# Attention and two MLP layers on one core: every other query in a tile, the accumulator form for small VectorE work, and another order at the border of the layers

## The chip, the cores and the metric

The kernel runs on one core of a Trainium2 chip. The metric is device time in microseconds (us); lower is better. The engines are TensorE (PE), VectorE (DVE), ScalarE (ACT), GpSimd (POOL) and SyncE (SP), which issues most of the DMAs. Each engine works through its own queue in order, and semaphores hold the queues together.

## The reference

```python
# attention: batch 2, 12 heads, 448 queries, head size 64, all float32
scores = matmul(q, k.T) / sqrt(64)
scores = cap * tanh(scores / cap)
scores = scores - max(scores, axis=-1)
attn = exp(scores)
attn = attn / (sum(attn, axis=-1) + 1e-09)
x = matmul(attn, v)                  # -> x: 896 tokens x 768
# first MLP: 768 -> 2048 -> 768
h = x @ moe_w_in
g = where(h > 0, h, exp(minimum(h, 0)) - 1)
x = g @ moe_w_out
# second MLP, the same sizes
h = x @ moe2_w_in
out = maximum(0.01 * h, h) @ moe2_w_out
```

## The kernel before

**Precision.** A float32 operand is split into a rounded part (hi) and the rest (lo), both of the type fp32r that TensorE takes at full rate. A product is three matmuls: hi x hi, hi x lo, lo x hi. So each operand needs a rounding and a subtraction on some engine first.

**Attention.** 24 heads, each in two halves, make 48 steps; `STEPS` is 55, since the work is pipelined. A half is two tiles of 112 queries. In step s, TensorE transposes the probabilities of half s-2 (eight transposes of 112x112), makes the scores of half s+1 (four matmuls) and multiplies by v (`values`: six matmuls of heads 0 to 7, called direct, in every step; from head 8 on eight matmuls in every odd step). ScalarE does the tanh (L589), two exp (L599) and the hi part of the transposed probabilities, p_hi (L608). VectorE does two maxima (L753, a tensor_scalar with an accumulator), p_lo (L760), and in every odd step `invert`: row_den = row_sum + eps (L768, 112x4 elements) and its reciprocal. The sums of a head's rows are four numbers per partition; SP stores the inverses to DRAM (`store_inv`) and loads them back, broadcast over partitions (`load_inv`), as inv_all. For direct heads VectorE then scales the values by inv_all (`scale_o`, L781), which TensorE's values of the head two further on wait for; for the others it adds the two halves of the result (L791, L793), and GpSimd scales (L547). GpSimd splits k, q, v and x. In before, position p*4+t of inv_all belongs to query t*112+p, so a reader of inv_all in the order of the queries steps over four elements.

**Weights of the first layer in the attention.** From step 24 on TensorE also works on the first layer's hidden units. Three weight chunks (128x768) are rounded on VectorE in steps 12, 16 and 20 (`w_high`, L803), and GpSimd subtracts.

**The MLP layers.** Both use Strassen-Winograd products, named p1 to p7, in the order p1, p5, p6, p3, p7, p2, p4; four of them (`SUMS`) need sums of weight blocks, s_sum (`weight_sum`, L874). `second(l)` is the second matmul of layer l, in 28 items n of 18 matmuls each; `blocks` is the first matmul of layer two, as products (i, p) of nine matmuls each for block i. The order begins (0,p3) (0,p7) (0,p1) (0,p5) (0,p6) (1,p1) (1,p5) (1,p6) (1,p3) (1,p7) (0,p2) (0,p4). Its operands are sums of results of layer one: `x_sum` makes them (L893), `x_high` on ScalarE rounds them (L650), `x_low` on VectorE subtracts (L889). `add_to(0, "p4", ...)` is the last result of layer one, y21, which p2 and p4 need. A product's result is taken out of its PSUM bank by `block_keep` (p1, L662), `block_add` (L934 to L947) and, behind ScalarE's `leak` (L670), `block_hidden` (L952). There are eight banks: product (1, p3) takes the bank of (0, p3) and waits for its block_hidden, (1, p7) that of (0, p7). `g_low` (L833) is the lo part of the second matmul's other operand, `second_sum` (L823) a sum for it, `weight_low` (L878) the lo part of weights. A weight row goes into a ring of four buffers, w_raw, loaded by SP.

## Time and profile before

| | |
|---|---|
| median of 3 runs | 583.68 us (581.99 to 586.25) |
| the profiled execution | 583.11 us, span 581.3 us |
| granted TensorE clock, mean | 0.997 |
| busy: PE, DVE, ACT, POOL | 558.3, 476.8, 353.8, 281.9 us |
| instructions | 8583 |
| DMA moved | 67.07 MB |

The span is the time from the first instruction to the last. Busy time of an engine is the sum of its instructions' durations, with overlaps counted once; matmuls are pipelined, so a busy TensorE is not one at its peak. The profile also gives the time in order for each engine, with the idle time in front of an instruction and the engine and line that ended it, and the durations of one line's instructions.

### The profile page before, as it was taken

The page shows a single profiled execution, that of the slowest core. Times are in us where ns is not written, and L with a number is a line of the kernel's source. Part 1 is how long each engine was busy: PE and PEld are TensorE (multiplying, and loading weights), DVE is VectorE, ACT ScalarE, POOL GpSimd, SP SyncE. Part 2 cuts the span into 40 slices and gives each one's busy share as a digit, 9 for nine tenths or more (in the row PEclk, how much of TensorE's full clock was granted, in tenths as well). Part 3 has the DMA queues.
Part 4 walks back from the last instruction along what each step waited for, and adds up shares of the span by engine and source line. Part 5 has one row for each costly group of instructions (what it writes and reads, how often), then busy time and mean ns, then how long its engine had stood idle before and what let it go on. Part 6 is the DMA issues. An engine that isn't in the chain of part 4 may idle for free. (4 is left out here: it accounts for less than half of the span.)

```text
span 581.3 us, 8583 instructions
## 1 busy us (share of the span) xinstructions
PE 558.3 (96%) x2908; PEld 500.5 (86%) x2908; DVE 476.8 (82%) x731; ACT 353.8 (61%) x606; POOL 281.9 (48%) x273
## 2 busy tenths in 40 slices
PE   6999889899999999999999999979999999999997
PEld 5777678788898999999999999969999997999997
DVE  5899999988897223787998998789999878999881
ACT  6999888999997355654644455355445445554440
POOL 6779998899976566553000001587567530000000
PEclk9999899999999999999999999999999999999999
DMA  6444455454332333334643432031112325446241
GB/s 173 106 138 124 123 133 154 126 133 134 104 87 65 96 105 111 110 110 131 227 156 122 152 109 82 1 109 55 55 55 70 93 84 188 141 133 216 83 162 56
DMA packets 34172, 67.07 MB, mean 115 GB/s; under 512 B 6864, under 2 KB 18768, under 8 KB 34128
## 3 DMA queue, kind: packets, MB, share of 16 engines
q1 hardware_dynamic: 33984, 66.28, 37.9%
q8 instruction: 24, 0.39, 0.3%
q14 instruction: 20, 0.16, 0.1%
q10 hardware_dynamic: 144, 0.23, 0.1%
HBM read 63.70 MB, written 2.80 MB: 114 GB/s over the span
## 5 line engine op out<-in xcount | busy, mean ns | idle before, releaser
L557 POOL TENSOR_TENSOR w_lo<-w_raw,w_hi 128x768 fp32r<-128x768 f32 (+1 forms) x62 | 105.7, 1706 | 57.4 <-ACT w_hi L619 56.9
L557 POOL TENSOR_TENSOR w_lo<-s_sum,w_hi 128x384 fp32r<-128x384 f32 x32 | 37.8, 1196 | 119.1 <-ACT w_hi L619 119.1
L619 ACT ACTIVATE w_hi<-s_sum 128x768 fp32r<-128x768 f32 (+1 forms) x64 | 43.4, 684 | 78.0 <-DVE s_sum L874 54.9
L619 ACT ACTIVATE w_hi<-w_raw 128x768 fp32r<-128x768 f32 (+1 forms) x77 | 56.5, 736 | 31.1 <-PE o_ps L1116 15.7
L599 ACT ACTIVATE soft<-soft,neg_max 112x448 f32<-112x448 f32 x96 | 63.3, 667 | 5.1 <-DVE soft L753 5.0
L753 DVE TENSOR_SCALAR_CACHE_REDUCE soft<-soft,neg_abs 112x448 f32<-112x448 f32 x96 | 60.6, 668 | 1.9 <-ACT soft L589 1.6
L760 DVE TENSOR_TENSOR p_lo<-probs_t,p_hi 112x896 fp32r<-112x896 f32 x37 | 40.2, 1088 | 11.7 <-ACT p_hi L608 11.5
L1114 PE MATMUL mlp_ps<-x_hi,w_hi 128*128 128x448 f32 x132 | 49.2, 373 | 0.4 <-issue 0.4
L1116 PE MATMUL mlp_ps<-x_hi,w_lo 128*128 128x448 f32 x132 | 48.2, 365 | 0.0
L1115 PE MATMUL mlp_ps<-x_lo,w_hi 128*128 128x448 f32 x132 | 48.2, 365 | 0.0
L589 ACT ACTIVATE soft<-scores 112x896 f32<-112x896 f32 x47 | 43.2, 919 | 7.5 <-PE scores L1075 7.5
L1074 PE MATMUL scores<-k_hi,q_stack 128*112 128x448 f32 x94 | 37.5, 399 | 4.1 <-ACT soft L589 2.6
L1088 PEld LDWEIGHTS probs_t<-ident,soft 112*112 112x112 f32 x296 | 30.0, 133 | 12.3 <-issue 6.8
L1088 PE MATMUL probs_t<-ident,soft 112*112 112x112 f32 x296 | 34.7, 260 | 5.7 <-DVE p_lo L760 4.9
L608 ACT ACTIVATE p_hi<-probs_t 112x896 fp32r<-112x896 f32 x37 | 33.7, 912 | 7.0 <-PE probs_t L1088 7.0
L1075 PE MATMUL scores<-k_lo,q_stack 128*112 128x448 f32 x94 | 34.9, 371 | 0.0
L798 DVE SCALAR_TENSOR_TENSOR b<-act_g,mlp_ps 128x448 f32<-128x448 f32 x22 | 13.6, 618 | 25.9 <-ACT act_g L628 25.8
L874 DVE TENSOR_TENSOR s_sum<-w_raw 128x768 f32<-128x768 f32 (+1 forms) x32 | 28.6, 895 | 5.0 <-issue 2.7
L878 DVE TENSOR_TENSOR w_lo<-s_sum,w_hi 128x768 fp32r<-128x768 f32 x32 | 30.4, 951 | 1.3 <-ACT w_hi L619 1.3
L833 DVE TENSOR_TENSOR g_first<-b,g_first 128x896 fp32r<-128x896 f32 x24 | 30.0, 1249 | 0.8 <-ACT g_first L638 0.8
L833 DVE TENSOR_TENSOR g_last<-b,g_last 128x896 fp32r<-128x896 f32 x24 | 27.9, 1161 | 2.2 <-ACT g_last L638 2.2
L1114 PEld LDWEIGHTS mlp_ps<-x_hi,w_hi 128*128 128x128 f32 x132 | 24.8, 188 | 2.7 <-issue 0.8
(236 smaller groups left out, 1749.4 us busy)
## 6 DMA issues: line engine op xcount, KB each, us to landing
w_raw<-w_units SPq DMA_DIRECT2D x120, 384.0 KB, 3.1
q_raw<-qT SPq DMA_DIRECT2D x24, 224.0 KB, 2.8
k_raw<-kT SPq DMA_DIRECT2D x23, 224.0 KB, 2.6
v_raw<-v_rows SPq DMA_DIRECT2D x24, 112.0 KB, 3.0
inv_all<-inv_rows SPq DMA_DIRECT2D x24, 112.0 KB, 3.2
y_t<-y_out SPq DMA_DIRECT2D x12, 224.0 KB, 2.8
inv_rows<-row_inv SPq DMA_DIRECT2D x24, 1.8 KB, 2.9
k_raw<-kT ACTq DMA_DIRECT2D x1, 224.0 KB, 3.3
```

What stands on the lines that cost most here:

```text
L557: pool.tensor_tensor(w_part(w_lo, n), w_source(n), f32(w_part(w_hi, n)), ALU.subtract).then_inc(w_lo_pool, 1)
L589: nc.scalar.activation(soft[0:QT, k % SOFT, :, :], scores_of(k)[0:QT, :, 0:SEQ], ACT.Tanh, scale=scale_reg).then_inc(tanh_done, 1)
L599: nc.scalar.activation(soft[0:QT, b, t, :], soft[0:QT, b, t, :], ACT.Exp, bias=neg_max[:, c, t:t + 1], scale=-1.0, accum_out=row_sum[:, h ...
L619: nc.scalar.activation(w_part(w_hi, n), w_source(n), ACT.Copy).then_inc(w_hi_done, 1)
L753: nc.vector.tensor_scalar(soft[0:QT, b, t, :], soft[0:QT, b, t, :], neg_abs[0:QT, 0:1], BIG, ALU.mult, ALU.min, accum_out=neg_max[:, c, t: ...
L760: nc.vector.tensor_tensor(p_lo[:, h % 2, :, cols].rearrange("p (a b) q -> p a b q", a=2), probs_of(k)[0:QT, :, 0:SEQ].rearrange("p a (b q) ...
L833: nc.vector.tensor_tensor(parts[:, 2:4, :], g_source(l, n)[0], f32(parts[:, 0:2, :]), ALU.subtract).then_inc(g_split, 1)
L1074: nc.tensor.matmul(dst[0:QT, t, 0:SEQ], q_stack[:, b, rows], k_hi[:, b, :], start=True, stop=False)
L1088: last = nc.tensor.transpose(probs_of(k)[0:QT, c // 2, col:col + QT], soft[0:QT, k % SOFT, t, c * QT:(c + 1) * QT], ident[:, :])
L1114: nc.tensor.matmul(dst, w_hi[:, r, blk], hi, start=start, stop=False)
L1115: nc.tensor.matmul(dst, w_hi[:, r, blk], lo, start=False, stop=False)
L1116: return nc.tensor.matmul(dst, w_lo[:, r, blk], hi, start=False, stop=stop)
```

## The change

1. `qT` is laid out by the host so that of 224 queries of a half the first tile holds the even and the second the odd ones (`by_tile`). The transposes write their 112 columns with a step of two, so that probabilities, values and inverses stand in natural order. `store_inv` writes two pieces of two numbers per partition in place of one of four, and `scale_o` and GpSimd's scaling read inv_all without a step.
2. row_den is made with `accum_out` into an unused tile (`unread`), and so are the three weight roundings on VectorE, in place of a copy.
3. At the border, the weight sums of block 1 move forward on VectorE; `x_low("p2")` moves in front of block_add(0, p6), and the x_sum behind it moves behind block_hidden(0, p7); on ScalarE `x_high("p2")` moves behind block_keep(0).
4. In `second(1)` the weight sum of item 5 moves behind g_low of item 4.

```diff
+        unread = sb("unread", [P, 2 + AHEAD])
...
-                sp.dma_start(inv_rows[h, :].rearrange("(p t) -> p t", t=NQ), row_inv[:, h % 2, :]
-                             ).then_inc(inv_stored[h % 2], 16)
+                sp.dma_start(inv_rows[h, :].rearrange("(a p t) -> p a t", a=2, t=2),
+                             row_inv[:, h % 2, :].rearrange("p (a t) -> p a t", a=2)).then_inc(inv_stored[h % 2], 16)
...
-                    rows = x_raw[:, b, :].rearrange("r (t p) -> r t p", t=NQ)
-                    pool.tensor_tensor(rows, rows, inv_all[:, b, :].rearrange("r (p t) -> r t p", t=NQ), ALU.mult
-                                       ).then_inc(x_scaled, 1)
+                    pool.tensor_tensor(x_raw[:, b, :], x_raw[:, b, :], inv_all[:, b, :], ALU.mult).then_inc(x_scaled, 1)
...
             x_high("p6")
-            x_high("p2")
             w_high(GEMM1 + 6)
...
+                if i == 0 and p == "p1":
+                    x_high("p2")
...
-                nc.vector.tensor_scalar(row_den[:, h % 2, :], row_sum[:, h % 2, :], EPS, 1.0, ALU.add, ALU.mult
-                                        ).then_inc(den_done, 1)
+                nc.vector.tensor_scalar(row_den[:, h % 2, :], row_sum[:, h % 2, :], EPS, 0.0, ALU.add, ALU.add,
+                                        accum_out=unread[0:QT, h % 2:h % 2 + 1]).then_inc(den_done, 1)
...
-                nc.vector.tensor_tensor(x_raw[rows, m % 2, :].rearrange("r (t p) -> r t p", t=NQ),
-                                        o_bank(h)[0:HD, :].rearrange("r (t p) -> r t p", t=NQ),
-                                        inv_all[0:HD, h % 2, :].rearrange("r (p t) -> r t p", t=NQ), ALU.mult
+                nc.vector.tensor_tensor(x_raw[rows, m % 2, :], o_bank(h)[0:HD, :], inv_all[0:HD, h % 2, :], ALU.mult
                                         ).then_inc(o_read, 1)
...
-                nc.vector.tensor_copy(w_part(w_hi, n), w_source(n)).then_inc(w_hi_dve, 1)
+                nc.vector.tensor_scalar(w_part(w_hi, n), w_source(n), 1.0, 0.0, ALU.mult, ALU.add, accum_out=unread[:, 2 + n:3 + n]
+                                        ).then_inc(w_hi_dve, 1)
...
+                    late = l == 1 and n == PQ
+                    if n + 1 < FULL2 and GEMM2[l] + n + 1 in SUM_ITEMS and not late:
                         weight_sum(GEMM2[l] + n + 1)
...
                     g_low(l, n)
+                    if late:
+                        weight_sum(GEMM2[l] + n + 1)
...
+            weight_sum(GEMM1 + BLOCK_AT[1, "p5"])
+            weight_sum(GEMM1 + BLOCK_AT[1, "p6"])
             x_low("p1")
...
+                if i == 0 and p == "p6":
+                    x_low("p2")
                 if p == "p6":
                     block_add(i, "p6")
                 if i == 0 and p == "p6":
                     block_add(0, "p3")
-                    x_low("p2")
+                    block_add(0, "p7")
                     block_hidden(0, "p3")
-                    block_add(0, "p7")
+                    block_hidden(0, "p7")
                     dve.wait_ge(xc_split, X_GROUPS.index("p2") + 1)
                     x_sum(y21, y21, y11, ALU.subtract)
-                    block_hidden(0, "p7")
...
-                        col = (c % 2) * 2 * QT + t * QT
-                        last = nc.tensor.transpose(probs_of(k)[0:QT, c // 2, col:col + QT],
+                        col = (c % 2) * 2 * QT + t
+                        last = nc.tensor.transpose(probs_of(k)[0:QT, c // 2, col:col + 2 * QT - 1:2],
                                                    soft[0:QT, k % SOFT, t, c * QT:(c + 1) * QT], ident[:, :])
...
+def by_tile(t):
+
+    return np.ascontiguousarray(t.reshape(NHEAD, P, 2, QT, 2).transpose(0, 1, 2, 4, 3)).reshape(NHEAD, P, SEQ)
```

VectorE's queue at the border, before, from the sums for block 0 to block_hidden(0, p7). L874 is a weight sum, L889 x_low, L893 x_sum, L885 add_to, L934 to L943 block_add, L952 block_hidden; u_even, u_odd and block_u are kept parts of a block, u_first is y21.

```order
L874 TENSOR_TENSOR s_sum<-w_raw 128x384
L889 TENSOR_TENSOR p_lo<-y,p_hi 128x1344
L893 TENSOR_TENSOR y<-y 128x1344
L889 TENSOR_TENSOR p_lo<-y,p_hi 128x1344
L893 TENSOR_TENSOR y<-y 128x1344
L889 TENSOR_TENSOR p_lo<-y,p_hi 128x1344
L885 TENSOR_TENSOR u_first<-u_first,probs_t 128x448
L885 TENSOR_TENSOR u_first<-u_first,mlp_ps 128x448
L885 TENSOR_TENSOR u_first<-u_first,probs_t 128x448
L874 TENSOR_TENSOR s_sum<-w_raw 128x384
L874 TENSOR_TENSOR s_sum<-s_sum,w_raw 128x384
L874 TENSOR_TENSOR s_sum<-w_raw,s_sum 128x384
```

The same place of the changed kernel, from the last sum for block 0 on (x2: it and the first for block 1).

```order
L874 TENSOR_TENSOR s_sum<-w_raw 128x384 x2
L874 TENSOR_TENSOR s_sum<-s_sum,w_raw 128x384
L889 TENSOR_TENSOR p_lo<-y,p_hi 128x1344
L893 TENSOR_TENSOR y<-y 128x1344
L874 TENSOR_TENSOR s_sum<-w_raw,s_sum 128x384
L889 TENSOR_TENSOR p_lo<-y,p_hi 128x1344
L893 TENSOR_TENSOR y<-y 128x1344
L874 TENSOR_TENSOR s_sum<-w_raw 128x384
L889 TENSOR_TENSOR p_lo<-y,p_hi 128x1344
```

The four sums of block 1 have moved from behind the three adds of y21 to before and between the x_lows.

A little further on in VectorE's queue, before, from block_add(0, p6) to block_hidden(0, p7):

```order
L934 TENSOR_TENSOR u_even<-p_even,scores 128x448
L936 TENSOR_TENSOR block_u<-u_even,scores 128x448
L939 TENSOR_TENSOR o_ps<-block_u,o_ps 128x448
L889 TENSOR_TENSOR p_lo<-u_first,p_hi 128x1344
L952 TENSOR_TENSOR b<-act_g,o_ps 128x448
L941 TENSOR_TENSOR u_even<-u_even,o_ps 128x448
L943 TENSOR_TENSOR o_ps<-block_u,o_ps 128x448
L893 TENSOR_TENSOR u_first<-u_first,y 128x1344
L952 TENSOR_TENSOR b<-act_g,o_ps 128x448
```

And in the changed kernel, whose lines 938 to 947 are the block_adds and 956 is block_hidden:

```order
L889 TENSOR_TENSOR p_lo<-u_first,p_hi 128x1344
L938 TENSOR_TENSOR u_even<-p_even,scores 128x448
L940 TENSOR_TENSOR block_u<-u_even,scores 128x448
L943 TENSOR_TENSOR o_ps<-block_u,o_ps 128x448
L945 TENSOR_TENSOR u_even<-u_even,o_ps 128x448
L947 TENSOR_TENSOR o_ps<-block_u,o_ps 128x448
L956 TENSOR_TENSOR b<-act_g,o_ps 128x448 x2
L893 TENSOR_TENSOR u_first<-u_first,y 128x1344
```

x_low(p2) stands in front of the adds, the two block_hidden (x2) follow them directly, and the x_sum is behind both.

VectorE at the start of `second(1)`, before, from g_low of item 3 to g_low of item 4:

```order
L833 TENSOR_TENSOR g_last<-b,g_last 128x896
L874 TENSOR_TENSOR s_sum<-w_raw 128x768
L823 TENSOR_TENSOR b<-b 128x896
L878 TENSOR_TENSOR w_lo<-s_sum,w_hi 128x768
L833 TENSOR_TENSOR g_last<-t_second,g_last 128x896
```

And changed, from the same g_low on:

```order
L833 TENSOR_TENSOR g_last<-b,g_last 128x896
L823 TENSOR_TENSOR b<-b 128x896
L878 TENSOR_TENSOR w_lo<-s_sum,w_hi 128x768
L833 TENSOR_TENSOR g_last<-t_second,g_last 128x896
L874 TENSOR_TENSOR s_sum<-w_raw 128x768 x2
```

The weight sum of item 5 has moved behind g_low of item 4, next to that of item 6 (x2).

## Rows read from the trace of the kernel before

**Rows 1.** Busy us (x instructions) by stretch, then clock, DMA share, GB/s.

```profile
core 0: us, PE busy (x) PEld busy (x) DVE busy (x) ACT busy (x) POOL busy (x), PEclk, DMA share, GB/s
60.00:120.00 60.00, 53.30 (x310) 45.57 (x308) 56.17 (x116) 51.93 (x103) 54.41 (x64) 0.97 0.50 133
240.00:300.00 60.00, 60.00 (x298) 55.60 (x297) 53.91 (x51) 34.03 (x49) 17.19 (x9) 1.00 0.47 152
```

**Rows 2.** ScalarE in time, tanh of steps 8, 9, 24: start, duration, instruction.

```profile
28.02 0.95 ACT L589 ACTIVATE soft<-scores 112x896 f32<-112x896 f32 x1
...
30.92 0.97 ACT L589 ACTIVATE soft<-scores 112x896 f32<-112x896 f32 x1
...
80.07 0.90 ACT L589 ACTIVATE soft<-scores 112x896 f32<-112x896 f32 x1
```

**Rows 3.** VectorE in order of time, steps 19 and 23.

```profile
60.64 1.07 DVE L768 TENSOR_SCALAR row_den<-row_sum 112x4 f32<-112x4 f32 x1
...
61.95 0.95 DVE L781 TENSOR_TENSOR x_raw<-o_ps,inv_all 64x448 f32<-64x448 f32 x1
...
74.52 0.84 DVE L768 TENSOR_SCALAR row_den<-row_sum 112x4 f32<-112x4 f32 x1
```

**Rows 4.** TensorE in order of time; in brackets, idle before and who ended it.

```profile
49.15 0.39 PE L1102 MATMUL o_ps<-p_hi,v_both 112*64 112x448 f32 x1 [0.99 <-DVE x_raw L781]
...
63.04 0.38 PE L1102 MATMUL o_ps<-p_hi,v_both 112*64 112x448 f32 x1 [2.22 <-DVE x_raw L781]
...
77.34 0.43 PE L1074 MATMUL scores<-k_hi,q_stack 128*112 128x448 f32 x1 [0.73 <-ACT soft L589]
```

**Rows 5.** Five lines of VectorE: duration ns min/median/max, first and last start.

```profile
L768 DVE TENSOR_SCALAR row_den<-row_sum x24: 153/426/1521, 17.6 to 186.9; 112x4 f32<-112x4 f32 x24
...
L803 DVE CAST w_hi<-w_raw x3: 552/930/1494, 44.4 to 71.6; 128x768 fp32r<-128x768 f32 x3
...
L753 DVE TENSOR_SCALAR_CACHE_REDUCE soft<-soft,neg_abs x96: 648/672/680, 8.0 to 178.0; 112x448 f32<-112x448 f32 x96
L753 DVE DVE_READ_ACCUMULATOR soft<-soft,neg_abs x96: 70/82/86, 8.6 to 178.6; 112x1 f32 x96
...
L793 DVE TENSOR_TENSOR x_raw<-x_raw,o_ps x16: 611/619/626, 79.6 to 193.9; 64x448 f32<-64x448 f32 x16
```

**Rows 6.** Two lines of GpSimd, durations; then GpSimd in order of time.

```profile
L552 POOL TENSOR_TENSOR x_lo<-x_raw,x_hi x12: 1152/1160/2564, 41.7 to 202.6; 128x448 fp32r<-128x448 f32 x12
...
L520 POOL TENSOR_SCALAR q_stack<-q_raw x23: 560/568/1565, 7.2 to 160.7; 128x448 fp32r<-128x448 f32 x23
...
74.19 1.14 POOL L526 TENSOR_TENSOR q_stack<-q_raw,q_stack 64x448 fp32r<-64x448 f32 x1
```

**Rows 7.** The page's DMA issues: out<-in, queue, count, KB each, us to landing.

```profile
inv_rows<-row_inv SPq DMA_DIRECT2D x24, 1.8 KB, 2.9
```

**Rows 8.** TensorE in order of time, transposes and scores.

```profile
59.07 0.93 PE L1088 MATMUL probs_t<-ident,soft 112*112 112x112 f32 x8
...
60.04 0.37 PE L1075 MATMUL scores<-k_lo,q_stack 128*112 128x448 f32 x1
60.25 0.37 PE L1074 MATMUL scores<-k_hi,q_stack 128*112 128x448 f32 x1
```

**Rows 9.** The border: TensorE, VectorE and ScalarE, in order of time.

```profile
379.95 0.44 PE L1114 MATMUL mlp_ps<-p_hi,w_hi 128*128 128x448 f32 x1 [0.86 <-POOL w_lo L557]
384.74 0.47 PE L1114 MATMUL o_ps<-p_hi,w_hi 128*128 128x448 f32 x1 [0.90 <-DVE b L952]
387.98 0.47 PE L1114 MATMUL o_ps<-p_hi,w_hi 128*128 128x448 f32 x1 [1.15 <-DVE b L952]
...
382.09 2.07 DVE L889 TENSOR_TENSOR p_lo<-u_first,p_hi 128x1344 fp32r<-128x1344 f32 x1
...
376.66 1.33 ACT L650 ACTIVATE p_hi<-u_first 128x1344 fp32r<-128x1344 f32 x1 [3.22 <-DVE u_first L885]
```

**Rows 10.** Start of the second layer's second matmul: VectorE, then TensorE.

```profile
486.05 0.96 DVE L874 TENSOR_TENSOR s_sum<-w_raw 128x768 f32<-128x768 f32 x1 [1.92 <-issue]
...
490.03 0.44 PE L1114 MATMUL scores<-g_last,w_hi 128*128 128x448 f32 x1 [0.82 <-DVE g_last L833]
```

More of the change, by code:

```diff
@@ L910, in second @@
                         add_to(l, "p2", y[2], kept_p1[l], y11_done)
-                    if n + 1 < FULL2 and GEMM2[l] + n + 1 in SUM_ITEMS:
+                    late = l == 1 and n == PQ
+                    if n + 1 < FULL2 and GEMM2[l] + n + 1 in SUM_ITEMS and not late:
                         weight_sum(GEMM2[l] + n + 1)
@@ L1004, in _ @@
             x_sum(y12, y12, y11, ALU.subtract)
+            weight_sum(GEMM1 + BLOCK_AT[1, "p3"])
             x_low("p5")
             x_sum(y11, y22, y11, ALU.add)
+            weight_sum(GEMM1 + BLOCK_AT[1, "p7"])
             x_low("p6")
@@ L1009, in _ @@
             add_to(0, "p4", y21, kept_u2[0], y21_done)
-            for p in SUMS:
-                weight_sum(GEMM1 + BLOCK_AT[1, p])
             for q in range(GEMM1 + 1, GEMM2[1] + 1):
                 i, p = BLOCK_SEQ[q - GEMM1 - 1]
+                if i == 0 and p == "p6":
+                    x_low("p2")
                 if p == "p6":
@@ L1249 @@
     arrays = {
-        "qT": twice(q),
+        "qT": by_tile(twice(q)),
         "kT": twice(k),
```

## The prediction, made before the changed kernel ran

> **What bounds the kernel now.** I read the busy time by stretch first [rows 1]. In the MLP (240 to 300 us) TensorE is busy 60.00 of 60 us: nothing on another engine can shorten that part. In the attention stretch from 60 to 120 us TensorE is busy only 53.30 us, with VectorE at 56.17, GpSimd at 54.41 and a granted clock of 0.97. The time is TensorE's work plus its idle time, so the question is which idle time the change removes.
>
> Second view: the starts of the tanh on ScalarE, one for each of the 48 steps [rows 2]. ScalarE's own four pieces of work (tanh, two exp, p_hi) give 2.90 us a step, as between steps 8 and 9. From step 9 (30.92) to step 24 (80.07) there are 15 steps in 49.15 us, where 15 x 2.90 is 43.50: **5.65 us are lost there**. After some 93 us TensorE is full again until about 110, from 110 to 135 ScalarE is full (each step that ends a unit gives it more work, and VectorE waits for it), and from 135 to 180 TensorE is full. So a VectorE saving after 93 us is worth nothing, and one before it is worth up to 5.65 us.
>
> Third view: VectorE in order of time [rows 3]. At 60.64 the sum over 112x4 elements (row_den) takes 1.07 us, then scale_o takes 0.95 us, and TensorE's values wait for scale_o: 2.22 us at 63.04, after 0.99 us at 49.15 [rows 4]. The mean clock of 0.97 over 60 to 120 us is 0.03 x 60 = 1.8 us of full speed lost; the loss lies from 64 to 68 us, at the lower level (1.2 of 2.4 GHz), right behind the wait of 2.22 us.
>
> **Small sums and roundings.** The same 112x4 sum takes from 153 to 1521 ns, median 426; the rounding of a weight chunk (CAST, three of them) 552 to 1494 ns. The maxima (L753), which use an accumulator, run 96 times under the same busy GpSimd in 648 to 680 ns: that form never waits [rows 5]. GpSimd sees the other half of it: x_lo has median 1160 ns and once, just before a CAST, 2564; the rounding of q median 568 and once, before another, 1565 [rows 6]. I conclude that VectorE's plain one-input forms exclude GpSimd, and the accumulator form doesn't.
>
> Cost of the new forms: the sum becomes its fixed part, some 0.16 us, plus an accumulator read of 0.08 (the read's median [rows 5]), 0.24 where 0.16 was its best. At 60.64 it saves 0.83 and at 74.52 0.84 - 0.24 = 0.60 [rows 3]; behind the first rounding it had the median, 0.43, and saves 0.19: 1.6 us of VectorE over the three places that matter. The rounding of 768 elements: 672 ns for 448 elements, and 0.75 to 1.04 ns for each of 320 more, so 0.91 to 1.0 us against a mean of 0.99 now: nothing on the sum, but the spike of 1.49 goes and GpSimd gets back at least 2.4 us (1.4 and 1.0 above).
>
> **Tiles of every other query.** With natural order in inv_all, scale_o no longer reads it with a step of four elements. The nearest row without such a step is the add into x_raw, 64x448 with one PSUM input, 619 ns [rows 5]: 0.95 - 0.62 = 0.33 us saved, for each of 8 heads, all before 77 us. GpSimd's scaling (8 of them, after 89 us) gets shorter too, in stretches that TensorE or ScalarE bound: nothing.
>
> The store of the inverses is now 224 pieces of 8 bytes, not 112 of 16. It lands in 2.9 us now [rows 7]; its price lies between 0 and as much again. Behind it on SP's queue stand the load of inv_all and the v load. The inverse made at 61.74 is first used two heads on, about 12 us later, and its way (store 2.9, load about 3) takes 6 to 7: even doubled the store is covered. I take 0; without that cover it would cost up to 2.9 us for each of the first heads.
>
> The transposes now write every second PSUM column. No row shows TensorE with such an output. Bound from one side: nothing. From the other: a step of four elements costs VectorE 0.33 us over 448 elements, 0.75 ns an element, so 84 ns for 112 columns and 84 x 384 = 32 us for all. Which is nearer? Eight transposes take 0.93 us with the last one's 0.26 us to its end, so (0.93 - 0.26)/7 = 96 ns each, 0.86 ns a column; the matmuls of scores follow each other in 0.21 us for 448 columns, 0.47 ns a column [rows 8]. A transpose writes at about half the rate that the bank takes otherwise, which leaves room for a written word of its own for each column. I take 0 and keep the 32 us as a rival. A gain is excluded: no fewer columns are written.
>
> **Sum for the attention part.** VectorE's work in two direct steps is now, by the rows around 50 us, 2 x 1.20 (maxima) + 2 x 1.01 (p_lo) + row_den and reciprocal 0.5 to 1.3 + scale_o 0.95 = 5.9 to 6.7 us, against 5.80 for ScalarE; afterwards 2 x 1.20 + 2 x 1.01 + 0.5 + 0.65 = 5.6. So it has 0.2 us to spare in two steps, but each of three roundings of 0.95 us in four steps puts it 0.95 - 0.4 = 0.55 us behind. TensorE will thus still wait for scale_o behind a rounding, some 0.4 to 0.5 us in place of 0.99 and 2.22, and the clock should not fall. Of the 5.65 us lost I leave 0.9 for that: 4.75. Behind step 24 TensorE soon has a backlog of its own, and I count nothing more there. **Attention: 4.8 us**, from 2.5 (only the three row_dens and the first scale_os count, 1.6 + 3 x 0.33) to 6.5. What is late next? GpSimd: it finishes q for head 12 at 74.19 + 1.14 = 75.33 [rows 6], 2.0 us before its scores begin at 77.34 [rows 4], gets 2.4 or more back and must be up to 4.8 earlier; that about cancels. Then ScalarE's 2.90 us a step, at which the early part can't be beaten.
>
> **The border between the layers.** TensorE waits three times: 0.86 us for a w_lo of block 1, 0.90 and 1.15 us for block_hidden of (0, p3) and (0, p7) [rows 9], 2.9 us. The first is late because the four sums for block 1 stand behind add_to(0, p4), and w_hi and w_lo behind them. The change puts the sums into the time in which VectorE waits for x_high before each of three x_lows (1.4 to 1.8 us by the timeline), where sums of 0.6 to 0.7 us fit; block 1's last weight row has landed by about 361, when the first of them comes up. So the 0.86 goes. Two products of 1.83 us (nine matmuls of 0.203) on from 379.95 - 0.86, the next one, (1, p3), could begin at 382.75. Its wait is for the chain x_low(p2), block_add of p6, p3, p7, block_hidden(p3). Worked out from rows: y21 is complete when x_high(p2) can start, at 376.66, which takes 1.33 to 378.0, x_low(p2) then 1.6 to 2.1 (2.07 with GpSimd beside it), the five adds and the maximum 6 x about 0.6 = 3.7: 383.5 to 384.0, where it was 384.74. A wait of about 1.0 us is left in place of 2.9. Block_hidden(p7) now follows directly and is not late. The x_sum for p4 moves behind both: it starts 384.1, x_high(p4) and x_low(p4) add 1.6 + 1.3 + 1.8 = 388.8; (0, p4) starts four products of 1.83 after 381.0 plus the wait, at 389.1: just in time. **Border: 1.9 us**, from 0.9 (p4 late by 1) to 2.4.
>
> **The second layer's start.** VectorE idles 1.92 us before the sum at 486.05, because its weights have not landed; behind it in the queue stand second_sum, w_lo and g_low, and TensorE waits 0.82 us for that g_low [rows 10]. With the sum behind g_low, these three run from 484.06 and end at about 487, 2.9 us earlier, and TensorE passes at 489.05 instead of 490.03. The sum itself starts 487 instead of 486; ScalarE's w_hi and g_high from it are needed by TensorE at 492.8, and g_low(5) comes at about 491.6. **1.0 us**, from 0.5 to 1.1.
>
> **Sum:** 4.8 + 1.9 + 1.0 = 7.7 us off. The profiled execution took 583.11 us for a span of 581.3; its own time would become 575.4. It lies 0.6 us under the median of the three runs (583.68), to which I add the same change: 583.68 - 7.7 = **576.0 us**. A measurement of this kernel can tell about 1%, 5.8 us, from no change.
>
> **Rivals.** (1) **Slower: the transposes pay for every second column.** 384 x 84 ns = 32 us; ScalarE's surplus hides at most 0.1 us in each of 16 direct steps and 1.3 us in steps 20 to 23, some 3 us: 583.7 - 7.7 + 29 = 605. It decides against the change from 7.7 + 3 = 10.7 us on all transposes, 28 ns each. For it: no row of such an output; against: the transposes' slow pace [rows 8]. (The Trainium skill, "SBUF — State Buffer", section "Door 1: The DMA port swizzle", notes that "any non-contiguous PSUM access pattern significantly slows down matmuls", since a line of PSUM holds two fp32 values. By it the result would be on this side; but it asks for two hits in a line, and one hit in twice the time could do. No run here shows it yet.) 14%.
> (2) **Only part is kept:** GpSimd (or the q and k loads behind the store) becomes late at head 12, ScalarE's 2.90 holds the rest, and attention gives 2.5; the border gives 0.9. 2.5 + 0.9 + 1.0 = 4.4: 579.3. For it: GpSimd's 54.41 busy us of 60 [rows 1]. 22%.
> (3) **The new forms do not do what they should:** row_den waits as before, since it waits for something else. Then scale_o's 0.33 us (1.5 in all) and the two borders remain: 583.7 - 1.5 - 2.9 = 579.3. The maxima's 680 ns at most speak against it. 6%.
> (4) Forecast: 58%, itself 573.5 to 578.
>
> **Chances.** Under 577.8 (faster by over 1%): nearly all of the forecast and a little of (2): 0.60. Within 1%: the rest of these, and (3), and a few slight transposes costs: 0.27. Slower by over 1%: 0.13, most of (1). The range reaches from 571.5 (attention 6.5, border 2.4, layer start 1.1, and the spread of the runs) to 582, past (2) and (3); only (1) is left out.
>
> **What would show it.** Row_den at most 0.3 us everywhere, roundings alike at 0.9 to 1.0, scale_o at 0.62; x_lo never at 2.5. The clock 1.00 between 60 and 70 us. Tanh of step 24 at 75 to 76, and its step to step 25 still above 3.4. Transposes: 0.93 us for eight; 1.6 would prove rival (1). At the border one wait of about 1 us before an o_ps product and none for w_lo; no wait of TensorE for g_last at the first product of p5. I would be wrong if GpSimd's L526 ended less than half a microsecond before the scores, or if the lost 5.65 us came from another chain than row_den and scale_o.

## The result, and the profile after

The changed kernel takes **595.52 us** (median of 4 runs, 594.68 to 596.68) against 584.33 of the kernel before (4 runs beside it): ratio 1.0193, interval 1.0165 to 1.0222. It is 11 us slower; the forecast was 576.0, and the range ended at 582.

First the page of the changed kernel: its head, the DMA packets, the chain that ended last, and the DMA issues (queue, count, KB each, median us from issue to landing).

```profile
span 592.9 us, 8610 instructions
...
DMA packets 36860, 67.07 MB, mean 113 GB/s; under 512 B 9552, under 2 KB 21456, under 8 KB 36816
...
PE 69%; DVE 10%; DMA 9%; ACT 5%; issue 3%; POOL 2%; SPq 2%; DVEq 0%; ACTq 0%; POOLq 0%
...
q_raw<-qT SPq DMA_DIRECT2D x24, 224.0 KB, 3.9
k_raw<-kT SPq DMA_DIRECT2D x23, 224.0 KB, 4.0
v_raw<-v_rows SPq DMA_DIRECT2D x24, 112.0 KB, 4.2
inv_all<-inv_rows SPq DMA_DIRECT2D x24, 112.0 KB, 4.3
...
inv_rows<-row_inv SPq DMA_DIRECT2D x24, 1.8 KB, 5.2
```

Two things stand out. DMA holds 9% of the chain that ended last, in a kernel whose transfers were meant to be hidden (in kernels 1 and 3 below it holds 1% and 2%). And the last line, the store of the inverses, lands in 5.2 us where [rows 7] had 2.9, for the same 1.8 KB. The packets say what is different about it: 36860 here, 34172 in the kernel before, and the difference of 2688 is 24 stores x 112 more pieces.

The same from the side of the waits, 20 to 110 us of the changed kernel (us in total, times, longest), and below them the waits of SP's queue from 20 to 100:

```profile
DVE x_raw L782 <- DMA inv_all<-inv_rows: 16.2, 8, 3.4
ACT soft L599 <- DVE soft L754: 13.6, 9, 3.6
PE o_ps L1111 <- DVE x_raw L782: 10.3, 6, 2.9
```

```profile
SPq L466 <- DMA inv_rows<-row_inv: 47.0, 10, 6.6
SPq L435 <- POOL k_lo L525: 3.2, 1, 3.2
```

In the kernel before, VectorE never waited for inv_all in that stretch; SP waited 27.6 us for the store to land and 13.3 us for GpSimd to free k's buffer. Now SP spends 47.0 us on the store, all eight scale_o (L782) wait for inv_all, TensorE waits for scale_o and ScalarE's exp for the maxima behind it on VectorE. Behind three of TensorE's waits (they end at 46.78, 71.24 and 88.59 us) the granted clock falls, to a mean of 0.72 in each of the stretches 46 to 52, 70 to 76 and 88 to 94 us. By 0.28 x 18 us, an estimate, that is up to 5 us of full speed, where the kernel before lost 1.7 in the same way. It is part of the loss below, and a consequence of the waits.

The instructions that [rows 3] to [rows 6] priced: duration in ns, min/median/max.

```profile
L769 DVE TENSOR_SCALAR_CACHE_REDUCE row_den<-row_sum x24: 136/146/148, 17.9 to 199.6; 112x4 f32<-112x4 f32 x24
L769 DVE DVE_READ_ACCUMULATOR row_den<-row_sum x24: 73/82/84, 17.9 to 199.7; 112x1 f32 x24
...
L802 DVE TENSOR_SCALAR_CACHE_REDUCE w_hi<-w_raw x3: 933/933/936, 48.8 to 81.0; 128x768 fp32r<-128x768 f32 x3
...
L782 DVE TENSOR_TENSOR x_raw<-o_ps,inv_all x8: 617/618/619, 30.8 to 87.8; 64x448 f32<-64x448 f32 x8
...
L552 POOL TENSOR_TENSOR x_lo<-x_raw,x_hi x12: 1126/1154/1164, 42.7 to 215.1; 128x448 fp32r<-128x448 f32 x12
...
L1097 PE MATMUL probs_t<-ident,soft x296: 257/259/394, 11.1 to 197.3; 112*112 112x112 f32 x148
```

Every part did to its own instruction what was forecast: no row_den over 0.15 us plus the read, roundings at 0.93, scale_o at 0.618 in place of 0.95, no x_lo at 2.5, and transposes at a median of 259 ns, as before. The time went elsewhere.

**How the two traces are compared below.** Each matmul of one kernel is matched with the same one of the kernel before, and the difference of their starts is TensorE's **position** (minus is ahead). The changed kernel: +7.9 us at 60 us, +11.2 at 95, +12.7 from 125 to 375 (all of it in attention), +10.9 at 389 (behind the border's first two waits), +13.2 at 478, +11.7 at 491 (the second layer's start gives 1.4), +11.6 at the end; the spans differ by 592.9 - 581.3 = 11.6. The border of the changed kernel, TensorE in order of time:

```profile
388.35 0.44 PE L1123 MATMUL scores<-p_hi,w_hi 128*128 128x448 f32 x1 [0.21 <-DVE p_lo L889]
...
397.09 0.47 PE L1123 MATMUL o_ps<-p_hi,w_hi 128*128 128x448 f32 x1 [1.08 <-DVE b L956]
...
403.11 0.44 PE L1123 MATMUL scores<-p_hi,w_hi 128*128 128x448 f32 x1 [0.28 <-DVE p_lo L889]
```

This answers to [rows 9]: no wait for w_lo, one of 1.08 us for block_hidden, and two short ones behind x_low that were not foreseen, 0.21 for x_low(p6) and 0.28 for x_low(p4). The three waits of before, 2.91 us, are 1.57 now: **1.3 us** gained, of which a position at 389 us shows 1.76 because the 0.28 comes only after it (and because positions carry the 0.1 us or so of the distances between matmuls, last section). Where [rows 10] had a wait of 0.82 us at the second layer's start, the changed kernel has none from 494 to 506 us.

### The profile page after: what moved, and what is told of

Same layout as the page of the kernel before. It is cut to its first block, busy times and chain, and to the rows that moved or that the text cites. A ratio compares the mean times of both kernels' runs of the same rounds, so it can differ in the third digit from the quotient of the medians.

```text
span 592.9 us, 8610 instructions
## 1 busy us (share of the span) xinstructions
PE 563.6 (95%) x2908; PEld 503.2 (85%) x2908; DVE 468.8 (79%) x758; ACT 353.9 (60%) x606; POOL 275.1 (46%) x273
## 2 busy tenths in 40 slices
DMA packets 36860, 67.07 MB, mean 113 GB/s; under 512 B 9552, under 2 KB 21456, under 8 KB 36816
## 4 chain that ended last, share of the span: by engine, by line
PE 69%; DVE 10%; DMA 9%; ACT 5%; issue 3%; POOL 2%; SPq 2%; DVEq 0%; ACTq 0%; POOLq 0%
PE mlp_ps L1123 7%; PE mlp_ps L1124 7%; PE mlp_ps L1125 7%; PE o_ps L1123 6%; PE o_ps L1125 6%; PE o_ps L1124 6%; DMA inv_rows<-row_inv 5%; PE scores L1123 4%; PE scores L1125 4%; PE scores L1124 4%; PE probs_t L1125 3%; PE probs_t L1124 3%; PE probs_t L1123 3%; DMA inv_all<-inv_rows 3%; PE probs_t L1097 3%
## 5 line engine op out<-in xcount | busy, mean ns | idle before, releaser
L557 POOL TENSOR_TENSOR w_lo<-w_raw,w_hi 128x768 fp32r<-128x768 f32 (+1 forms) x62 | 104.2, 1682 | 56.7 <-ACT w_hi L619 54.1
L761 DVE TENSOR_TENSOR p_lo<-probs_t,p_hi 112x896 fp32r<-112x896 f32 x37 | 40.2, 1087 | 12.5 <-ACT p_hi L608 12.2
L874 DVE TENSOR_TENSOR s_sum<-w_raw 128x768 f32<-128x768 f32 (+1 forms) x32 | 29.3, 920 | 3.5 <-DMA w_raw<-w_units 2.0
```

Source lines behind the costliest of these rows:

```text
L557: pool.tensor_tensor(w_part(w_lo, n), w_source(n), f32(w_part(w_hi, n)), ALU.subtract).then_inc(w_lo_pool, 1)
L761: nc.vector.tensor_tensor(p_lo[:, h % 2, :, cols].rearrange("p (a b) q -> p a b q", a=2), probs_of(k)[0:QT, :, 0:SEQ].rearrange("p a (b q) ...
```

## Why the store was not covered

The prediction let the store grow for nothing, since "the inverse made at 61.74 is first used two heads on, about 12 us later". SP's queue in order of time shows what became of those 12 us. First the kernel before (start, issue time, line, transfer; k, q, store, load of inv_all, v):

```profile
26.67 0.35 SPq L433 DMA_DIRECT2D k_raw<-kT  x1
27.78 0.35 SPq L438 DMA_DIRECT2D q_raw<-qT  x1
28.17 0.43 SPq L447 DMA_DIRECT2D inv_rows<-row_inv  x1
30.81 0.45 SPq L464 DMA_DIRECT2D inv_all<-inv_rows  x1
31.30 1.10 SPq L443 DMA_DIRECT2D v_raw<-v_rows  x1
```

The inverse of head 1 is made on VectorE at 23.57 us. SP is then still waiting for the store of head 0 to land (until 25.21); after that come the load of head 0's inverses, v, and the k and q loads, of which each waits a little for GpSimd to free its buffer. The store of head 1 is issued only at 28.17. The load of inv_all waits for it until 30.81 and takes some 3.2 us more (the page's median there), to about 34.0; scale_o reads at 35.43. Of 11.9 us from the inverse to its use, **4.6 pass before the store is issued**, and the true cover is 1.4 us. The changed kernel, same head:

```profile
27.93 1.05 SPq L435 DMA_DIRECT2D k_raw<-kT  x1
29.02 0.43 SPq L440 DMA_DIRECT2D q_raw<-qT  x1
29.50 0.43 SPq L449 DMA_DIRECT2D inv_rows<-row_inv  x1
33.67 0.45 SPq L466 DMA_DIRECT2D inv_all<-inv_rows  x1
```

Store to load takes 4.17 us in place of 2.64, and inv_all comes 1.13 us too late. What makes it worse from head to head is SP's **round**, the time from one head's store to the next. SP waits for each store to land before it goes on, so a slower store makes the round longer. In the kernel before, the first stores are issued at 22.33, 28.17 and 33.99 us, 5.8 us apart, which is the pace of the two steps of a head (2 x 2.90). In the changed kernel they are issued at 22.62, 29.50, 36.21 and 43.43, 6.7 to 7.2 us apart. SP cannot keep the pace: the time from a head's inverse to its store grows from 4.6 to 5.6, 6.5 and 7.4 us for the first four heads. A fixed cover is used up at about 1 us a head. VectorE, two steps on and later:

```profile
37.39 0.62 DVE L782 TENSOR_TENSOR x_raw<-o_ps,inv_all 64x448 f32<-64x448 f32 x1 [1.13 <-DMA inv_all<-inv_rows]
...
46.01 0.62 DVE L782 TENSOR_TENSOR x_raw<-o_ps,inv_all 64x448 f32<-64x448 f32 x1 [3.02 <-DMA inv_all<-inv_rows]
...
62.21 0.62 DVE L782 TENSOR_TENSOR x_raw<-o_ps,inv_all 64x448 f32<-64x448 f32 x1 [2.92 <-DMA inv_all<-inv_rows]
```

Last line against [rows 4]: row_den is 0.15 us in front of it, as planned, and the 2.22 us that TensorE waited there are 2.71 (at 62.98), for a new reason.

## The experiments

Theory S: the store's 224 pieces of 8 bytes are all of the loss. Rival B: the tiles' layout costs by itself (transposes into every second PSUM column, order of loads). The question of the place on the queue is that of kernel 4; its two answers are named in the expectation there. Ratios are against the kernel before, measured beside each on the same chip: 583.49 us for the first four, 583.7 for the next four, 584.37 for the last four.

**1. The change without the tiles** (store, scale_o, GpSimd's scaling, transposes and q's order as before; accumulators, border, second layer as changed).

> The change without its first part: tiles, transposes, store of the inverses and scale_o as before; accumulator forms and both reordered places kept. Theory S (the store of the inverses in 8-byte pieces lands 2.3 us later, SP stands behind it, scale_o gets inv_all late): the loss goes and the gains of the rest remain, attention 2 to 3.5 us, border 1.9, second layer 1.0, so 577 to 579, DMA landing of the store 2.9 us again, no wait of VectorE for inv_all. Rival A (the accumulator forms shift VectorE and GpSimd so that SP's waits for k and q come closer together): the landing times of k and q stay near 4 us and the kernel stays above 588.

579.3 us (578.74 to 580.58), ratio 0.9924 [0.9893, 0.9954]. No wait for inv_all; position -3.6 from 95 to 375 us; k and q land in 2.9 and 3.1 us, so rival A is out. The parts other than the tiles are together a gain, 4.2 us, a little less than expected.

**2. The tiles alone** (the reverse).

> The first part alone on the kernel before. Theory S: all of the loss and the gain of scale_o, so about 595 to 598, the store landing at about 5 us and VectorE waiting some 14 to 17 us for inv_all. Rival A: the tiles alone cost little, 580 to 586.

601.01 us (598.76 to 602.56), 1.0282 [1.0242, 1.0323]; position +17.9 at 150 us; the store lands in 5.2 us. The loss belongs to the tiles, and the rest of the change makes good some 5 of it. It is larger than the 595 to 598 expected, although VectorE waits only 9.6 us for inv_all from 20 to 110 us and not 14 to 17: the granted clock, 0.988 in the mean, also falls behind TensorE's waits (40 to 44 and 56 to 65 us), and row_den, without its accumulator, takes up to 2.9 us.

**3. The whole change with the store in 112 pieces of 16 bytes**, its four inverses in the tile's order, and the reader takes them in pairs:

```diff
-  sp.dma_start(inv_rows[h, :].rearrange("(a p t) -> p a t", a=2, t=2), row_inv[...].rearrange("p (a t) -> p a t", a=2))
+  sp.dma_start(inv_rows[h, :].rearrange("(p t) -> p t", t=NQ), row_inv[:, h % 2, :])
-  nc.vector.tensor_tensor(x_raw[rows, m % 2, :], o_bank(h)[0:HD, :], inv_all[0:HD, h % 2, :], ALU.mult
+  nc.vector.tensor_tensor(x_raw[...].rearrange("r (a p t) -> r a p t", a=2, t=2), o_bank(h)[...] (same),
+                          inv_all[0:HD, h % 2, :].rearrange("r (p a t) -> r a p t", a=2, t=2), ALU.mult
```

> The change with a store of 112 pieces of 16 bytes again; the inverses then lie as (query pair, half, two) and scale_o and GpSimd's scaling read inv_all in pairs, with a step of four between pairs. Theory S: the store lands at 2.9 us, the wait for inv_all goes, scale_o costs between 0.62 and 0.95 us; 575 to 579. Rival B (the stepped output of the transposes or the new layout of q costs TensorE time): stays above 585.

579.0 us (578.1 to 579.69), 0.9921 [0.9894, 0.9949]; the store lands in 3.1 us. Its waits for the inverses, 20 to 110 us:

```profile
PE o_ps L1115 <- DVE x_raw L784: 1.5, 4, 0.5
DVE x_raw L784 <- DMA inv_all<-inv_rows: 0.7, 1, 0.7
```

16.2 us of waiting have become 0.7 with everything else of the change in place; the reader's pairs are the only other difference. That is theory S, and rival B is out: transposes and q's order are as in the changed kernel.

**4. The whole change, 8-byte pieces, but the store issued ahead of the step's k and q loads.**

```diff
+  if s % 2 == 0 and 0 <= (s - 4) // 2 < NHEAD: store_inv((s - 4) // 2)   # now ahead of load_k, load_q
```

> The change with the store in 8-byte pieces, but issued on SP ahead of the k and q loads of its step instead of behind them. Theory S in its queue form (the store's own waiting behind k and q eats the cover): the store is issued 4 to 5 us earlier, its longer landing is covered, scale_o waits under 1 us in all, 576 to 581. Rival C (the many small packets slow every load by about 1 us wherever the store stands): q and k still land at 3.8 to 4.0 us and half of the loss stays, 585 to 591.

583.19 us (581.32 to 585.78), 1.0006 [0.9984, 1.0028], between the two expectations. The place on the queue gives back 12 of the 16.5 us between the changed kernel and kernel 3. But neither answer holds as it was put. The first store is issued at 18.08 us in place of 22.62, 4.5 us earlier, yet the stores still follow each other 7.0 to 7.2 us apart at first (18.08, 25.25, 32.22, 39.26): the earlier place is a head start for some heads and not a shorter round. TensorE's waits for scale_o come back, 1.10 us until 43.17 and 2.55 until 57.69, and behind the second the clock is at the lower level until some 64 us. The store still lands in 5.3 us, and the k and q loads, now right behind it, in 5.4 and 5.1 (2.6 and 2.8 before); VectorE waits 4.2 us for inv_all. The pieces are slow wherever they stand, and what lies beside them in time is slow too.

**5. The accumulators alone** (row_den and the roundings as in the change's diff, nothing else).

> The kernel before with one part of the change alone: the small sum (row_den) and the roundings of the weight chunks on VectorE get an accumulator; tiles, store, border and second layer as before. Theory F (the accumulator forms free VectorE and GpSimd from each other, and this is all that the attention stretch gains once the store is out of the way): row_den 0.14 us plus a read of 0.08 everywhere, roundings 0.93, and TensorE from step 24 on about 3.6 us earlier than in the kernel before, as in the kernel without the tiles (3.65 us). The time 3.6 us less than before: 579.5 to 580.5, less up to 1 us either way for what the MLP makes of it. Theory G (the 3.65 us came from the three parts together): under 2 us at step 24, 582 to 583.

581.09 us (579.5 to 584.45), 0.9953 [0.9933, 0.9974]. Position -3.45 from 95 to 110 us, as in the kernel without the tiles, then -2.2: behind a wait of 1.82 us its clock fell (see the last section). Theory F holds for the place at step 24; in the time it is only 2.6 us, and the expected 579.5 to 580.5 was missed.

**6. The border alone.**

> The kernel before with the reordered border between the layers alone. If the border's gain is its own (1.7 to 1.8 us of TensorE's position from 375 to 389 us, as in the three kernels that have it so far), TensorE is level with the kernel before until 375 us and 1.8 us ahead at 389, with waits of about 0.2, 1.1 and 0.3 us there in place of 0.86, 0.90 and 1.15; the time 581.5 to 582.5, since the kernels with the border gave a part of the gain back in the second layer at a slightly longer distance from matmul to matmul. If the border pays only where TensorE arrives late or early (by the other parts), its place is under 1 us ahead at 389.

583.77 us, 1.0001 [0.9986, 1.0016]. TensorE goes from +0.45 at 375 us to -1.28 at 389, 1.73 us, as in all kernels that have the border, and to -0.82 at 400. Its waits there are 0.20, 1.22 and 0.17 us, as expected, 1.59 for 2.91 of before. The time missed the expected 581.5 to 582.5: a gain of 1.3 us is below what the runs' spread of 3 us shows.

**7. Tiles alone, store in 112 pieces of 16 bytes.**

> The kernel before with tiles of every other query alone (the transposes write every second PSUM column, the first matrix comes in the new order of queries), but with the store of the inverses as in the kernel before, 112 pieces of 16 bytes; scale_o reads the inverses in pairs with a step of four elements. Theory S (the store's size of piece is all of the price of the tiles): the store lands in about 3 us, no wait of over 0.5 us for inv_all behind step 8, scale_o 0.62 us; VectorE saves 0.33 us for each direct head, 1 to 1.5 us up to step 24; the time 582 to 583.5, 18 us less than with the tiles and 8-byte pieces alone (601.0). Rival B (the layout itself costs something, in transposes or in the order of the loads): over 586.

583.41 us (581.34 to 585.8), 1.0005 [0.9985, 1.0024], against 601.01 for the same tiles with 8-byte pieces. **The size of the piece is worth 17.6 us**, and the layout costs nothing. It gains little by itself too, 0.85 us of position: scale_o is 0.617 us, but the plain rounding (1.50 us at 56.86) and row_den (1.08 us at 60.49) still get in each other's way with GpSimd's work, whose x_lo takes 2.19 us at 55.76, and TensorE waits for GpSimd instead:

```profile
62.83 0.39 PE L1103 MATMUL o_ps<-p_hi,v_both 112*64 112x448 f32 x1 [1.79 <-POOL v_both L537]
```

**8. A dose: the kernel before with the store in 448 pieces of 4 bytes**, same 1.8 KB.

```diff
-  sp.dma_start(inv_rows[h, :].rearrange("(p t) -> p t", t=NQ), row_inv[:, h % 2, :]
+  sp.dma_start(inv_rows[h, :].rearrange("(t p one) -> p t one", t=NQ, one=1), row_inv[...].rearrange("p (t one) -> p t one", one=1)
```

> The kernel before with the store of the inverses in 448 pieces of 4 bytes (in plain order of the queries), nothing else changed but that scale_o and GpSimd's scaling read the inverses without a step. A dose of theory S: 112 pieces of 16 bytes land in 2.9 us and 224 of 8 bytes in 5.2; if the landing goes by the number of pieces, 448 take 9 to 10 us, each direct head waits some 4 to 5 us more than with 224, and the eight direct heads and the clock that falls behind these waits cost a good deal more than the 17.6 us of the tiles alone: 620 to 640 us. If what counted were the order of the elements and not the pieces (rival B), the store would land in about 3 us and the time lie between 581 and 584. If the price were paid by the bytes or once per store, it would land in 5 to 6 us and the time lie at 598 to 605.

**701.72 us**, 1.2044 [1.2003, 1.2084]. Its DMA issues and packets:

```profile
DMA packets 42236, 67.07 MB, mean 96 GB/s; under 512 B 14928, under 2 KB 26832, under 8 KB 42192
...
q_raw<-qT SPq DMA_DIRECT2D x24, 224.0 KB, 5.0
k_raw<-kT SPq DMA_DIRECT2D x23, 224.0 KB, 4.4
...
inv_rows<-row_inv SPq DMA_DIRECT2D x24, 1.8 KB, 10.2
```

The landing came close to the 9 to 10 us expected: 2.9, 5.2 and 10.2 us for 112, 224 and 448 pieces of the same bytes, 2.3 us for the first 112 more and 5.0 for the next 224, **some 21 ns a piece**. It follows the number of pieces; neither the order of the elements nor the bytes explain it. (The Trainium skill, "DMA: Bandwidth & Descriptors", section "Why a DMA increments its semaphore by 16 and not by 1", states that one descriptor moves one contiguous run of the last dimension; the packet counts, +112 and +336 a store, agree.) The time missed the expected 620 to 640 by far. I had counted the eight direct heads only, but with 10.2 us the store is the longest thing on SP's queue for all 24 heads: VectorE's reciprocal waits 86.2 us for the store before last, and GpSimd's scaling 73.9 for inv_all. The 24 stores are issued from 22.30 to 303.50 us, 12.2 us apart in the mean, where before it is 22.33 to 190.70, 7.3 us apart: 113 of the 118 us are this longer round, and TensorE's clock at 0.932 in the mean is a part of them.

```profile
L772 DVE RECIPROCAL row_inv<-row_den 112x4 f32<-112x4 f32 x24 | 4.3, 178 | 86.2 <-DMA inv_rows<-row_inv 86.2
...
L547 POOL TENSOR_TENSOR x_raw<-x_raw,inv_all 128x448 f32<-128x448 f32 x8 | 9.2, 1147 | 85.2 <-DMA inv_all<-inv_rows 73.9
```

**9. Kernel 3 with the store issued first as well.**

> The whole change, but the store of the inverses stays in 112 pieces of 16 bytes and is issued ahead of the step's k and q loads on SP's queue. In the kernel with the 16-byte store alone (579.0 us) the store is issued behind the k and q loads, and TensorE's waits for scale_o are gone already. Theory S: nothing is left to win in the store, since scale_o has its inverses in time either way: 578 to 579.5. Rival: the store's place still holds the first direct heads (steps 8 to 14) back; then step 24 begins over 1 us before 75.7 and the time is 576.5 to 578. Against it: the k and q loads stand behind the store's wait for the reciprocal and may become late for GpSimd, which would show as TensorE waiting at the scores and a time above 580.

**576.98 us** (574.73 to 578.36), 0.9853 [0.979, 0.9916]: faster than both kernels. Step 24's tanh starts at 74.99 us (80.07 in [rows 2], 75.69 in kernel 3), so the time is that of the rival: the first direct heads were still held a little, though by 0.70 us and not by the over 1 us that it asked for. The first stores are now issued at 18.08, 23.91, 29.97 and 35.74 us, 5.8 to 6.1 apart. TensorE's waits for scale_o from 20 to 110 us, and SP's from 20 to 100:

```profile
PE o_ps L1115 <- DVE x_raw L784: 0.8, 2, 0.4
```

```profile
SPq L435 <- POOL k_lo L525: 31.0, 13, 3.7
...
SPq L466 <- DMA inv_rows<-row_inv: 3.8, 5, 1.9
```

SP now waits for GpSimd to free k's buffer, which costs nothing, and hardly for the store. The interval overlaps that of kernel 3, so the last 2 us between them are seen in the trace and not settled by the times.

**10. The second layer's moved sum alone.**

> The kernel before with one move alone: in the second layer the sum of block 1's weights stands behind g_low, not ahead of it. If the gain there is its own, TensorE is level with the kernel before until 485 us and 1.0 to 1.4 us ahead from 491 on (the wait of 0.82 us at 490.03 gone); 582.3 to 583 us. If the gain in the whole change came only with an earlier border, nothing moves at 491.

582.75 us, 0.9973 [0.9937, 1.0008]. Position -1.22 at 478 us, -2.41 at 491: 1.19 us at its place, as forecast. The -1.2 it has already behind attention is no doing of the change, which touches nothing there; see 12.

**11 and 12. Second profiles** of the kernel without the tiles and of the kernel before.

> The same kernel as the one without the tiles, for a second profile. Its first profile has a wait of 1.8 us of TensorE at 112 us with no fall of the clock behind it, where the kernel with the accumulators alone has the same wait and the clock at 0.66 and 0.50; and in the MLP its matmuls of 448 columns follow each other in 0.2067 us from 386 to 476 and from 494 us on, and in 0.2027 elsewhere. If both are a matter of the single execution, the second profile shows the fall or the stretches at 0.2067 us elsewhere, with the same instructions in the same order; if they belong to the program, it shows the same stretches within some us.

> The kernel before, for a second profile. Its first profile has matmuls at 0.2067 us only from 481.5 to 493.8 us, and the clock at the lower level from 64 to 68 us behind the wait of 2.22 us. If the longer distance is a matter of the single execution, it stands elsewhere or is longer here (all of the MLP at it would make 6 us more); if it belongs to the program, it stands at the same place. The fall of the clock behind 2.2 us of waiting should come again if a wait of that length always brings it.

579.87 and 583.0 us (one run each). The kernel without the tiles has a position of -1.9 behind attention where its first profile had -3.6, by waits alone (1.13 us at 56.31 that the first did not have). The kernel before, twice, TensorE at the same matmul, first and second profile:

```profile
63.04 0.38 PE L1102 MATMUL o_ps<-p_hi,v_both 112*64 112x448 f32 x1 [2.22 <-DVE x_raw L781]
```

```profile
62.24 0.38 PE L1102 MATMUL o_ps<-p_hi,v_both 112*64 112x448 f32 x1 [1.13 <-DVE x_raw L781]
```

There are four profiles with an unchanged attention part: the kernel before, 12, 10 and 6. The wait at this place is 2.22, 1.13, 0.98 and 2.23 us in them, and the clock falls behind it in the two where it is 2.2 and in neither of the others. Their positions behind attention are 0, -0.4, -1.2 and +0.45, and the time lost from step 9 to step 24, 5.65 us in the prediction, is 5.65, 4.9, 4.3 and 6.2. So the prediction's starting point was one draw of two kinds, and since the two profiles of the kernel without the tiles differ by 1.7 us, one profile tells a position behind attention to 1 or 2 us only.

## Why the prediction was wrong

**The step that failed** is the store's price in the part on the tiles, "even doubled the store is covered. I take 0". The size was inside its bounds (2.9 to 5.8, measured 5.2). The cover was not there: it was counted from the reciprocal to scale_o, and it left out the 4.6 us (7.2 for the inverse made at 61.74) that the store waits in SP's queue, and that SP waits for every store to land, so that its round grew from 5.8 to some 7 us a head. The next sentence had a price of the right size for that case, "up to 2.9 us for each of the first heads", eight of them 23 us at most; measured 17.6 (kernels 2 and 7), the falls of the clock behind the waits included. It stood in no rival and no chance, so the range could not hold it. The loads beside the store (k, q, v, inv_all), slower by 1.1 to 1.4 us each, were not priced at all; rival (2) named them and then priced only a lost gain.

**Rival (1), the slower side**, was the wrong mechanism. Transposes into every second PSUM column cost nothing: a median of 259 ns in both kernels, 96 ns from one to the next in both, and kernel 7 at 1.0005. (The sentence of the Trainium skill quoted there, "SBUF — State Buffer", section "Door 1: The DMA port swizzle", that such patterns slow matmuls, is not borne out for these fp32 transposes; the measurement decides. What the page says of two hits in a line is said of SBUF's lines.)

**Rival (3)** is out: the accumulator forms do not wait, in any run, and alone they give 0.9953.

**The other terms were about right.** Border 1.9 (0.9 to 2.4), measured 1.3: two short waits behind x_low were missed, and the chain to block_hidden was added up 0.2 us too late (378.0 + 1.6 to 2.1 + 3.7 is 383.3 to 383.8). Second layer 1.0, measured 1.2 to 1.4, above its bound of 1.1. Attention 4.8 from 2.5 to 6.5: once the store keeps its 16-byte pieces, TensorE is 5.0 us ahead at 95 us (kernel 3; 3.7 behind the fall of its clock) and 5.75 if it is issued first (kernel 9), each to 1 or 2 us. The border and the second layer alone do not show in the times (1.0001 and 0.9973, both intervals hold 1), only in the traces.

The forecast's 7.7 us is near what kernel 9 measures, 584.37 - 576.98 = 7.4, but kernel 9 also moves the store, which the change does not. Its profile is 5.75 us ahead at 375, 7.51 at 389, gains another 1.28 at the second layer's start and ends 5.34 ahead, the rest given back in the MLP (below), so that the agreement of the two numbers is partly luck.

**The stepped read** need not be given up for that: kernel 3's scale_o takes 617 ns with pairs of inverses four elements apart, as fast as the 618 of the plain order, where single elements with that step took 950. (The Trainium skill, "SBUF — State Buffer", section "Door 1: The DMA port swizzle", has lines of 16 bytes that want two hits each; pairs make two and singles one, and the trace agrees.) The store was cut into halves of its pieces for a gain that its reader could have had without.

## What to carry to other kernels

A transfer's cover runs from its issue, not from the moment its data are ready: read the queue in order of time, and subtract what stands ahead of it before you call a slower transfer hidden. Then compare the queue's round with the pace of the loop: if the queue waits for the transfer in each round and the round becomes longer than the pace, the delay adds up from round to round and uses up any cover. Count the pieces of a small store and not its bytes, and where order must change, change it in the reader in runs of two elements. A cost with a cover needs a rival with the cover gone and the price times the number of repeats, since such a wait repeats each turn of the pipeline.

## What the hardware showed that was not expected

**Small pieces delay their neighbours.** With 224 pieces the k and q loads, issued just ahead of the store, and the v load, issued once it has landed and as the next one comes, land in 4.0, 3.9 and 4.2 us (2.6, 2.8 and 3.0 before), though their bytes and their own pieces are the same. In kernel 4, with k and q right behind the store, they land in 5.4 and 5.1. What the loads and the store compete for, no run shows.

**Two distances between matmuls at a full clock.** In the MLP, matmuls of 448 columns follow each other in 0.2027 us in some stretches and 0.2067 in others, at a granted clock of 1.00 in both. 410 to 440 us, the kernel before and then the kernel without the tiles (first profile); see the matmul records after PE busy:

```profile
410.00:440.00 30.00, 30.00 (x150) 27.81 (x149) 29.49 (x45) 14.09 (x29) 19.33 (x17) 1.00 0.23 70
```

```profile
410.00:440.00 30.00, 30.00 (x147) 27.25 (x146) 29.35 (x44) 12.73 (x26) 18.43 (x17) 1.00 0.20 63
```

The slower distance held from 386 to 476 and from 494 us on there; in its second profile only from about 494 on; in kernel 9 from 384 us to the end, an estimated 3 to 4 us (190 us at 2% more); in the two profiles of the kernel before, for 12 us and never. It differs between executions of one program, so it is no property of an edit, and of the 2.2 us that the changed kernel's position lost between 389 and 478 us it took some 1.7 (the rest are the border's later waits). What sets it stays open, and so does whether it makes the spread of 4 to 6 us between the runs of one kernel.

**The clock does not always fall behind the same wait.** All profiles but that of kernel 8, thirteen, have one wait of TensorE of 1.80 to 1.82 us for p_lo, somewhere between 109 and 132 us. Behind it the granted clock falls in three of them (kernels 2, 3 and 5, about 1.3 us of position each) and stays at 1.00 in ten. The stretch behind it in kernel 5, then in kernel 1 (us, five engines' busy time, clock, DMA share, GB/s):

```profile
112.00:114.00 2.00, 2.00 (x12) 1.79 (x13) 1.93 (x5) 1.97 (x7) 2.00 (x4) 0.66 0.69 195
114.00:116.00 2.00, 2.00 (x7) 1.79 (x6) 1.65 (x4) 2.00 (x3) 2.00 (x2) 0.50 0.53 175
```

```profile
112.00:114.00 2.00, 2.00 (x15) 1.87 (x14) 1.93 (x5) 1.97 (x5) 2.00 (x4) 1.00 0.86 255
114.00:116.00 2.00, 2.00 (x11) 1.86 (x10) 1.66 (x4) 2.00 (x4) 2.00 (x2) 1.00 0.58 167
```

0.50 is 1.2 of 2.4 GHz. VectorE's work ahead of the wait is the same in both, to a few hundredths of a us. In the kernel before the clock fell behind 2.22 us of waiting (64 to 68 us), while the changed kernel waited 2.71 us there and kept 1.00 from 64 to 68; it fell only behind the next wait, 2.49 us, which ended at 71.24. So a wait does not decide by its length alone. And the 1.8 us of clock that the prediction read at that place were not all to be gained: kernel 12, the same program, had no fall there and was only 0.4 us ahead behind attention.
